# Attention and two expert layers: wider moving operands for the gate and for v, and products of ones around the first two tiles

## The chip, the cores and the metric

The kernel runs on one core of a Trainium2 chip. The time is the device time of one execution in microseconds (us). A core has a matrix engine (TensorE, in the rows PE for its products and PEld for the loading of its stationary operand), VectorE (DVE), ScalarE (ACT), GpSimd (POOL) and a queue for transfers (SP). TensorE's clock has two levels here, 1.2 GHz and 2.4 GHz; the rows give the granted share of the full one (0.50 or 1.00).

## The reference, cut to what matters

```
# attention: B, H, S, D = 4, 8, 768, 48; x is its result, 3072 rows of 384
for t in range(S):
    cur = einsum('bhd,bhe->bhde', u * k[:, :, t], v[:, :, t])
    y[:, :, t] = einsum('bhd,bhde->bhe', r[:, :, t], state + cur)
    state = w * state + einsum('bhd,bhe->bhde', k[:, :, t], v[:, :, t])
# first expert layer: 8 experts, each takes the 384 rows of largest logit (greedy)
logits = x @ w_gate                       # 384 x 8
out[mask] = relu(x[mask] @ w1[e]) @ w2[e]
# second expert layer: all rows through all 8 experts, weighted by a balanced softmax
out += P[:, e:e + 1] * (relu(x @ w1[e]) @ w2[e])
```

## The kernel before

The attention is computed in chunks: the 3072 rows are 24 tiles (`T`) of 128 rows, six (`C`) for each batch. Within a tile the recurrence is written as products: a tile's `scores` (128 x 128 for each of 8 heads, from `rkT`, which holds r and k turned and scaled by powers of w), masked to the strictly earlier rows by `mask`, times v; plus r times the `state` at the tile's start; plus each row's own term (`own`). `outer_of` makes what the tile adds to the state.

All engines run their own hand-written order, tied by semaphores. On TensorE the order of one step t is `scores_of(t)`, `outer_of(t)`, `turn_x(t - 2)` (three transposes of x), `y_of(t - 1)`, `gate(t - 3)` (the logits of a tile: three products of the turned x with `gate1`, 8 columns wide). After the loop come `turn_x` and `gate` of the last tiles and `y_of(T - 1)`: turn 22, gate 21, y 23, gate 22, turn 23, gate 23. Every product is in f32, and one f32 product is two LDWEIGHTS and two MATMUL instructions in the trace (a transpose is one of each). So a tile has 16 instructions for the scores, 8 for the outer products, 3 for the transposes, 8 with the state (96 columns), 16 with v (48 columns, L479) and 6 for the gate (8 columns, L496).

POOL makes the constants first (`ones_f`, `ident`, `ones_bf`, masks, zeros; each counts up `const_ready`, and POOL, DVE and PE wait for all `CONSTS`), then index tables, then for each tile `keys` (k_tok for the outer product), `scale_r`, `own_products`. DVE computes the powers of w (`decay`, `growth`), then for each tile `mask`, `scale_k`, `x_tile`, `next_state`, `own_rows`. Before tile 0 PE turns the table `growth_out` by four transposes (L503); DVE copies it to `growth_tok`, which `keys` needs. `keep_logits` on ACT copies the logits out of bank 7, for tiles 0 to 19 ahead of the end and for the last four at the end. y is summed in bank 4, columns 0 to 383; bank 7 holds only the logits in this stage, columns 0 to 191.

Then the next block begins: the search for the first layer's assignment (small products `count` and `step` between VectorE's steps) with the first layer's expert products filled in as soon as an expert's rows are known, and then the second layer's expert products, back to back.

Of the kernel before, what the change touches and what calls it, by code (L numbers as in the profile page):

```python
# [26 lines left out]
P = 128  # L27
# [37 lines left out]
def attention_moe_kernel(nc, shape, rk_turned, rkv_rows, w_cols, u_rows, moe_w_gate, moe_w1, moe_w2,  # L65
                         moe2_w_gate, moe2_w1, moe2_w2, out, x_dram):
    B, H, S, D = shape
    DM = H * D
    E = moe_w_gate.shape[2]
    F = moe_w1.shape[3]  # L70
    C = S // P
    T = B * C
# [4 lines left out]
    DT = DM // P  # L77
# [14 lines left out]
    SLOTS = 6  # L92
    assert S % P == 0 and D <= HW and DM % P == 0 and F % P == 0 and CAP % P == 0 and N % NT == 0

    with ExitStack() as whole:
        def sb(ctx, name, shape, dt=F32):
            return ctx.enter_context(nc.sbuf_tensor(name, shape, dt))
# [105 lines left out]

        with ExitStack() as early:
            x_rows = sb(early, "x_rows", [P, T, DM])
            gate1 = sb(early, "gate1", [P, DT, E])

            with ExitStack() as ctx:
# [21 lines left out]
                y_ps = banks[4][:, 0:DM]  # L231
                outer_ps = banks[5][:, 0:DM]
                xT_ps = banks[6][:, 0:DM]
                logit_ps = banks[7][:, 0:T * E]
                table_ps = banks[6]

                rkT_loaded = [sem(ctx, f"rkT_loaded{c}") for c in range(SLOTS)]
# [12 lines left out]
                logit_ready = sem(ctx, "logit_ready")  # L250
                dve_chain = sem(ctx, "dve_chain")
                same_set, logits_ahead = sem(ctx, "same_set"), sem(ctx, "logits_ahead")
                CONSTS = 8

                outers = [sum(1 for t in range(n) if t % C < C - 1) for n in range(T + 1)]
# [5 lines left out]
                with nc.Block() as block:  # L262
                    @block.sync
                    def _(sp):
                        def load_tile(t):

                            need(sp, x_ready, t - SLOTS + 1)
                            sp.dma_start(rkT[:, t % SLOTS], rk_turned[t]).then_inc(rkT_loaded[t % SLOTS], 16)
                            sp.dma_start(rows_in[:, t % SLOTS], rkv_rows[t]).then_inc(rows_loaded[t % SLOTS], 16)

                        def store_tile(t):
                            sp.wait_ge(x_ready, t + 1)
                            sp.dma_start(x_dram[t * P:(t + 1) * P, :], x_rows[:, t]).then_inc(x_stored, 16)

                        sp.dma_start(w_col[:], w_cols).then_inc(w_loaded, 16)
                        load_tile(0)
                        sp.dma_start(u_tok[:], u_rows).then_inc(u_loaded, 16)
                        load_tile(1)
                        load_tile(2)
                        sp.dma_start(gate1[:], moe_w_gate).then_inc(gates_loaded, 16)  # L280
                        sp.dma_start(gate2[:], moe2_w_gate).then_inc(gates_loaded, 16)
                        for t in range(3, SLOTS):
                            load_tile(t)
                        for t in range(SLOTS, T):
                            load_tile(t)
                            store_tile(t - SLOTS)
                        for t in range(T - SLOTS, T):
                            store_tile(t)

                    @block.gpsimd  # L290
                    def _(pool):
# [11 lines left out]
                                                pattern=[[1, P]], channel_multiplier=-1).then_inc(const_ready, 1)  # L303
                        nc.gpsimd.memset(state[:], 0.0).then_inc(const_ready, 1)
                        nc.gpsimd.memset(k_tok[:, :, :, D:HW], 0.0).then_inc(const_ready, 1)
                        pool.wait_ge(const_ready, CONSTS)

                        def numbers(out, pattern, base=0, down=0):
# [133 lines left out]
                    @block.tensor  # L442
                    def _(pe):
                        def scores_of(t):
                            pe.wait_ge(r_scaled, t + 1)
                            pe.wait_ge(k_scaled, t + 1)
                            need(pe, masked, 2 * (t - 1))
                            for q in range(HP):
                                for hh in range(2):
                                    part = slice(hh * HW, (hh + 1) * HW)  # L450
                                    last = nc.tensor.matmul(score_ps[t % 2][hh][:, q * P:(q + 1) * P], rkT[part, t % SLOTS, 1, q],
                                                            rkT[part, t % SLOTS, 0, q], start=True, stop=True)
                                    if q == HP - 1:
                                        last.then_inc(scored, 1)

                        def outer_of(t):
                            pe.wait_ge(k_tok_ready, outers[t + 1])
                            pe.wait_ge(rows_loaded[t % SLOTS], loads(t))
                            need(pe, state_ready, 2 * outers[t])
                            for q in range(HP):  # L460
                                last = nc.tensor.matmul(outer_ps[:, q * 2 * D:(q + 1) * 2 * D],
                                                        k_tok[:, t % 2, 2 * q:2 * q + 2, :].rearrange("p h d -> p (h d)"),
                                                        rows_in[:, t % SLOTS, 2, q * 2 * D:(q + 1) * 2 * D], start=True, stop=True)
                            last.then_inc(outer_ready, 1)

                        def y_of(t):
                            c = t % C
                            pe.wait_ge(rows_loaded[t % SLOTS], loads(t))
                            need(pe, x_ready, t)
                            if c > 0:  # L470
                                pe.wait_ge(state_ready, 2 * outers[t])
                            pe.wait_ge(masked, 2 * t + 2)
                            for q in range(HP):
                                if c > 0:
                                    nc.tensor.matmul(y_ps[:, q * 2 * D:(q + 1) * 2 * D], rkT[:, t % SLOTS, 0, q],
                                                     state[:, c % 2, q].rearrange("p h d -> p (h d)"),
                                                     start=True, stop=False, skip_group_check=True)
                                for h in (2 * q, 2 * q + 1):
                                    last = nc.tensor.matmul(y_ps[:, h * D:(h + 1) * D], scores[:, t % 2, h % 2, q],  # L479
                                                            rows_in[:, t % SLOTS, 2, h * D:(h + 1) * D],  # L480
                                                            start=(c == 0), stop=True, skip_group_check=True)
                            last.then_inc(y_ready, 1)

                        def turn_x(t):
                            pe.wait_ge(x_ready, t + 1)
                            need(pe, xT_ready, t)
                            for d in range(DT):
                                last = nc.tensor.transpose(xT_ps[:, d * P:(d + 1) * P], x_rows[:, t, d * P:(d + 1) * P], ident[:])
                            last.then_inc(x_turned, 1)

                        def gate(t):
                            pe.wait_ge(xT_ready, t + 1)
                            if t == AHEAD:
                                pe.wait_ge(logits_ahead, 1)
                            for d in range(DT):
                                last = nc.tensor.matmul(logit_ps[:, t * E:(t + 1) * E], xT[:, t % 2, d], gate1[:, d],  # L496
                                                        start=(d == 0), stop=(d == DT - 1), skip_group_check=True)
                            last.then_inc(logit_ready, 1)

                        pe.wait_ge(const_ready, CONSTS)  # L500
                        for q in range(HP):
                            pe.wait_ge(growth_out_ready, q + 1)
                            last = nc.tensor.transpose(table_ps[:, q * P:(q + 1) * P], growth_out[:, q], ident[:])  # L503
                        last.then_inc(table_turned, 1)
                        for t in range(T):
                            scores_of(t)
                            if t == 2:
                                pe.wait_ge(tables_ready, 1)
                                pe.wait_ge(gates_loaded, 32)
                            if t % C < C - 1:  # L510
                                outer_of(t)
                            if t > 1:
                                turn_x(t - 2)
                            if t > 0:
                                y_of(t - 1)
                            if t > 2:
                                gate(t - 3)
                        turn_x(T - 2)
                        gate(T - 3)
                        y_of(T - 1)  # L520
                        gate(T - 2)
                        turn_x(T - 1)
                        gate(T - 1)
# [1017 lines left out]
```

## Time and profile before

| | |
|---|---|
| time, three runs | 2110.52, 2200.01, 2113.72 us; median 2113.72 |
| the profiled execution's own time | 2112.88 us |
| its span, first to last instruction | 2111.2 us |
| mean granted TensorE clock over the span | 0.974 |
| PE busy, PEld busy | 2049.4 us (97%), 1877.4 us (89%) |
| DVE, ACT, POOL busy | 842.6, 520.4, 361.9 us |
| attention stage | about 0 to 151 us of the span |

Times in rows are microseconds from the span's start unless marked ns. "L479" is a line of the kernel. A row of a timeline merges neighbouring instructions of one kind: start, time from the first's start to the last's end, and their count. In brackets stands how long the engine was idle before, and what released it. The ends of matmuls are modelled, so starts are the better measure of their pace.

### The profile page before, as it was taken

To read this page: it belongs to the slowest core of one execution; us is meant where nothing else is said; L and a number is where in the kernel's file an instruction comes from. 1 tells how busy PE (TensorE), PEld (TensorE's weight loads), DVE (VectorE), ACT (ScalarE), POOL (GpSimd) and SP (SyncE) were. 2 spreads that over 40 slices of the span, in tenths; PEclk is the share of its full clock that TensorE was granted. 3 is DMA by queue.
4 is the path that set the end of the run, shared out by engine and by line. 5 is a ranking of instruction groups with operands and counts; after the bars stand their busy time and mean duration, and the time that the engine had idled before them with its cause. 6 is when DMAs were issued, how large, how long until landed. Compare 5 with 4: busy or idle time off the path is not lost.

```text
span 2111.2 us, 31403 instructions
## 1 busy us (share of the span) xinstructions
PE 2049.4 (97%) x12372; PEld 1877.4 (89%) x12372; DVE 842.6 (40%) x1710; ACT 520.4 (25%) x915; POOL 361.9 (17%) x395
## 2 busy tenths in 40 slices
PE   8984999999999999999999999999999999999998
PEld 7983888899989999899998999989999899998997
DVE  7767777852532323223232232322323223232232
ACT  4540322244221311222122122121311122122121
POOL 8732111265000300030011003000300030012101
PEclk9985988999999999999999999999999999999999
DMA  7721222333000100010001000000100010000000
GB/s 275 238 92 72 100 75 76 110 139 124 1 1 0 60 0 0 0 60 0 0 6 53 0 0 30 30 0 0 60 0 0 0 60 0 0 0 15 27 17 30
DMA packets 18687, 92.33 MB, mean 44 GB/s; under 512 B 2880, under 2 KB 6080, under 8 KB 14528
## 3 DMA queue, kind: packets, MB, share of 16 engines
q1 hardware_dynamic: 13248, 56.85, 7.6%
q0 software_dynamic: 5376, 34.61, 4.5%
q8 instruction: 43, 0.70, 0.1%
q14 instruction: 20, 0.16, 0.0%
HBM read 82.01 MB, written 9.44 MB: 43 GB/s over the span
## 4 chain that ended last, share of the span: by engine, by line
PE 87%; DVE 4%; issue 1%; POOL 1%; DMA 1%; ACT 0%; DVEq 0%; POOLq 0%
PE bank L705 83%; PE bank L802 2%; PE bank L752 1%; PE bank L822 1%; DMA x_in<-x_dram,home 1%; DVE reached L1171 0%; DVE w_lo L1099 0%; DVE slot L1068 0%; POOL x_in L1420 0%; PE bank L808 0%; DVE w_lo L1104 0%; PE bank L745 0%; DVE choice L165 0%; DVE best L145 0%; DVE moved L1189 0%
## 5 line engine op out<-in xcount | busy, mean ns | idle before, releaser
L705 PE MATMUL bank<-x_hi,w_hi 128*128 128x512 f32 (+1 forms) x1344 | 522.2, 389 | 3.0 <-DVE h_lo L1053 3.0
L705 PE MATMUL bank<-x_hi,w_lo 128*128 128x512 f32 (+1 forms) x1344 | 516.2, 384 | 0.0
L705 PE MATMUL bank<-x_lo,w_hi 128*128 128x512 f32 (+1 forms) x1344 | 516.2, 384 | 0.0
L705 PE MATMUL bank<-w_hi,h_hi 128*128 128x384 f32 x1536 | 514.0, 335 | 0.0
L705 PE MATMUL bank<-w_hi,h_lo 128*128 128x384 f32 x1536 | 513.7, 334 | 0.0
L705 PE MATMUL bank<-w_lo,h_hi 128*128 128x384 f32 x1536 | 513.4, 334 | 0.0
L986 ACT ACTIVATE h_hi<-bank 128x512 fp32r<-128x512 f32 x384 | 229.6, 598 | 1128.6 <-PE bank L705 1128.6
L1378 DVE SCALAR_TENSOR_TENSOR h_lo<-bank,h_hi 128x512 fp32r<-128x512 f32 x384 | 265.8, 692 | 547.2 <-ACT h_hi L986 547.2
L705 PEld LDWEIGHTS bank<-x_hi,w_hi 128*128 128x128 f32 x1344 | 254.5, 189 | 48.4 <-issue 3.3
L705 PEld LDWEIGHTS bank<-x_hi,w_lo 128*128 128x128 f32 x1344 | 254.4, 189 | 45.1
L705 PEld LDWEIGHTS bank<-x_lo,w_hi 128*128 128x128 f32 x1344 | 254.5, 189 | 44.0
L196 POOL TENSOR_TENSOR w_lo<-w_raw,w_hi 128x384 fp32r<-128x384 f32 x80 | 81.0, 1044 | 1238.4 <-ACT w_hi L184 1238.4
L1407 DVE SCALAR_TENSOR_TENSOR sums<-bank,weight,sums 128x384 f32 (+1 forms) x168 | 103.8, 618 | 467.9 <-PE bank L705 467.9
L705 PEld LDWEIGHTS bank<-w_hi,h_hi 128*128 128x128 f32 x1536 | 288.3, 188 | 1.9
L705 PEld LDWEIGHTS bank<-w_lo,h_hi 128*128 128x128 f32 x1536 | 288.3, 188 | 1.9
L705 PEld LDWEIGHTS bank<-w_hi,h_lo 128*128 128x128 f32 x1536 | 288.3, 188 | 0.0
L1332 DVE TENSOR_TENSOR x_lo<-x2T,x_hi 128x1536 fp32r<-128x1536 f32 x49 | 86.3, 1761 | 39.7 <-ACT x_hi L949 39.7
L202 POOL TENSOR_TENSOR w_lo<-w_raw,w_hi 128x384 fp32r<-128x384 f32 x88 | 87.4, 1028 | 66.3 <-ACT w_hi L190 62.8
L949 ACT ACTIVATE x_hi<-x2T 128x1536 fp32r (+1 forms) x49 | 72.4, 1477 | 0.0
L705 PE MATMUL bank<-h_hi,w_hi 128*128 128x384 f32 x192 | 70.8, 369 | 0.0
L802 PEld LDWEIGHTS bank<-choice,reached 128*16 128x16 bf16 x1344 | 38.7, 89 | 36.0 <-DVE reached L1171 15.1
L802 PE MATMUL bank<-choice,reached 128*16 128x8 bf16 x1344 | 45.1, 175 | 25.7 <-DVE reached L1171 25.2
(187 smaller groups left out, 1544.4 us busy)
## 6 DMA issues: line engine op xcount, KB each, us to landing
w_raw<-moe_w_dram SPq DMA_DIRECT2D x16, 1536.0 KB, 6.6
rows_in<-rkv_rows_dram SPq DMA_DIRECT2D x24, 576.0 KB, 5.0
rkT<-rk_turned_dram SPq DMA_DIRECT2D x24, 512.0 KB, 3.9
x_dram<-x_rows SPq DMA_DIRECT2D x24, 192.0 KB, 5.0
x_in<-x_dram,home POOLq DMA_INDIRECT x24, 3.3
out_dram<-sums,home POOLq DMA_INDIRECT x24, 2.5
w_raw<-moe_w_dram,w_row POOLq DMA_INDIRECT x16, 7.3
u_tok<-u_rows_dram SPq DMA_DIRECT2D x1, 192.0 KB, 5.0
```

The source lines that it names most:

```text
L196: nc.gpsimd.tensor_tensor(w1_lo[:, :, cols], w1_raw[:, :, cols], w1_hi[:, :, cols].bitcast(F32), ALU.subtract)\
L202: nc.gpsimd.tensor_tensor(w2_lo[:, f], w2_raw[:, f], w2_hi[:, f].bitcast(F32), ALU.subtract).then_inc(w2_lo_done, 1)
L705: done = nc.tensor.matmul(out_tile, a, b, start=first and n == 0, stop=last and n == len(terms) - 1, skip_group_check=True)
L752: last = nc.tensor.matmul(logits2_ps[:, j * E:(j + 1) * E], x2T[:, d, CAP * s + j * P:CAP * s + (j + 1) * P], gate2[:, d], start=(d == 0), ...
L802: last = nc.tensor.matmul(count_ps, reached[:, t], choice[:, :, t], start=(t == 0), stop=(t == T - 1))
L822: last = nc.tensor.matmul(home_ps, is_place[:, :, t], token_at[:, :, :, t].rearrange("p a s -> p (a s)"), start=(t == 0), stop=(t == T - 1))
L949: nc.scalar.activation(x_hi[:], x2T[:, :, bass.ds(NT * g, NT)], ACT.Copy).then_inc(chunk_hi, 1)
L986: nc.scalar.activation(h_hi[:, f], hidden_ps[f % 4][:], ACT.Relu).then_inc(h_hi4, 1)
L1332: nc.vector.tensor_tensor(x_lo[:], x2T[:, :, bass.ds(NT * g, NT)], x_hi[:].bitcast(F32), ALU.subtract)\
L1378: nc.vector.scalar_tensor_tensor(h_lo[:, f], hidden_ps[f % 4][:], 0.0, h_hi[:, f].bitcast(F32), ALU.max, ALU.subtract).then_inc(h_lo4, 1)
L1407: nc.vector.scalar_tensor_tensor(row, out_ps[j][:, 0:DM], share, row, ALU.mult, ALU.add).then_inc(row_summed, 1)
```

## The change

Four things are changed in the attention stage. `gate1` is 128 columns wide instead of 8 for each third; columns 8 to 127 are set to 1.0 by POOL, and the gate's products write 128 columns of bank 7, from column 8t on; tile t + 1 overwrites what lies beyond its own first column. The products with v read their 48 columns twice (a repeated read) and write them to their place and to the spare columns 384 to 431 of bank 4. `keep_busy(n)` issues n products of ones, bf16, 512 columns each, into bank 7: 16 as soon as `ones_bf` is set, 2 before and 2 behind `scores_of(0)`, 4 before and 2 behind `scores_of(1)`. And the transfer of `gate1` now lands in three pieces for each partition.

```
-            gate1 = sb(early, "gate1", [P, DT, E])
+            gate1 = sb(early, "gate1", [P, DT, P])
-                logit_ps = banks[7][:, 0:T * E]
+                logit_ps = banks[7]
-                CONSTS = 8
+                CONSTS = 9
-                        sp.dma_start(gate1[:], moe_w_gate).then_inc(gates_loaded, 16)
+                        sp.dma_start(gate1[:, :, 0:E], moe_w_gate).then_inc(gates_loaded, 16)
                         nc.gpsimd.memset(k_tok[:, :, :, D:HW], 0.0).then_inc(const_ready, 1)
+                        nc.gpsimd.memset(gate1[:, :, E:P], 1.0).then_inc(const_ready, 1)
+                        def with_spare(h):
+                            partitions = y_ps.ap[0]
+                            return bass.AP(y_ps.tensor, y_ps.offset + h * D, [partitions, [DM - h * D, 2], [1, D]])
-                                    last = nc.tensor.matmul(y_ps[:, h * D:(h + 1) * D], scores[:, t % 2, h % 2, q],
-                                                            rows_in[:, t % SLOTS, 2, h * D:(h + 1) * D],
+                                    last = nc.tensor.matmul(with_spare(h), scores[:, t % 2, h % 2, q],
+                                                            rows_in[:, t % SLOTS, 2, h * D:(h + 1) * D].unsqueeze(1).to_broadcast([P, 2, D]),
-                                last = nc.tensor.matmul(logit_ps[:, t * E:(t + 1) * E], xT[:, t % 2, d], gate1[:, d],
+                                last = nc.tensor.matmul(logit_ps[:, t * E:t * E + P], xT[:, t % 2, d], gate1[:, d],
+                        def keep_busy(n):
+                            for _ in range(n):
+                                nc.tensor.matmul(banks[7][:].rearrange("p (a b) -> p a b", b=P), ones_bf[:],
+                                                 ones_bf[:].unsqueeze(1).to_broadcast([P, 4, P]), start=True, stop=True,
+                                                 skip_group_check=True)
+
+                        pe.wait_ge(const_ready, 3)
+                        keep_busy(16)
                         pe.wait_ge(const_ready, CONSTS)
...
                         for t in range(T):
+                            if t < 2:
+                                keep_busy(2 + 2 * t)
                             scores_of(t)
+                            if t < 2:
+                                keep_busy(2)
```

## Rows read from the trace of the kernel before

**Rows 1.** The page: granted clock in 40 slices; the chain that ended last

```profile
PEclk9985988999999999999999999999999999999999
...
PE 87%; DVE 4%; issue 1%; POOL 1%; DMA 1%; ACT 0%; DVEq 0%; POOLq 0%
```

**Rows 2.** Windows: stretch, length, busy of PE, PEld, DVE, ACT, POOL; granted clock; DMA share; GB/s

```profile
0.00:22.00 22.00, 12.46 (x84) 10.87 (x84) 14.90 (x32) 5.64 (x17) 18.35 (x47) 1.00 0.82 314
22.00:140.00 118.00, 117.53 (x1173) 114.51 (x1173) 89.50 (x144) 67.18 (x259) 90.80 (x81) 1.00 0.61 209
140.00:142.00 2.00, 1.92 (x17) 1.83 (x17) 1.85 (x6) 0.91 (x4) 0.00 (x0) 0.95 0.28 99
142.00:151.00 9.00, 8.23 (x39) 7.74 (x37) 2.61 (x5) 2.02 (x8) 0.00 (x0) 0.50 0.06 23
```

**Rows 3.** Timeline of PE's products at the beginning

```profile
8.55 1.48 PE L503 MATMUL bank<-ident,growth_out 128*128 128x128 f32 x4 [8.55 <-ACT growth_out L556]
10.47 2.08 PE L451 MATMUL bank<-rkT 64*128 64x128 f32 x16 [0.44 <-DVE rkT L384]
12.48 2.02 PE L461 MATMUL bank<-rows_in,k_tok 128*128 128x96 f32 x8
...
20.57 1.16 PE L451 MATMUL bank<-rkT 64*128 64x128 f32 x16
22.10 1.10 PE L461 MATMUL bank<-rows_in,k_tok 128*128 128x96 f32 x8 [0.37 <-DVE state L424]
```

**Rows 4.** Timelines of POOL and, in the last row, DVE at the beginning

```profile
1.11 0.20 POOL L295 MEMSET ones_bf<- 128x128 bf16 x1
...
2.28 0.73 POOL L304 MEMSET state<- 128x768 f32 x1
...
11.01 1.00 POOL L335 TENSOR_TENSOR k_tok<-rows_in,growth_tok 128x384 f32<-128x384 f32 x1 [1.23 <-DVE growth_tok L390]
...
18.59 1.45 POOL L335 TENSOR_TENSOR k_tok<-rows_in,growth_tok 128x384 f32<-128x384 f32 x1
...
9.10 1.22 DVE L384 TENSOR_TENSOR rkT<-rkT,growth 128x512 f32<-128x512 f32 x1
```

**Rows 5.** Transfers by issue, 0 to 30 us: count, KB, us to landing

```profile
gate<-moe_w_gate_dram SPq DMA_DIRECT2D x2, 12.0 KB, 7.8
```

**Rows 6.** Timeline of the weight loads within y_of at the full clock

```profile
24.15 0.53 PEld L479 LDWEIGHTS bank<-rows_in,scores 128*128 128x128 f32 x4
24.60 0.30 PEld L475 LDWEIGHTS bank<-state,rkT 128*128 128x128 f32 x2
24.82 0.53 PEld L479 LDWEIGHTS bank<-rows_in,scores 128*128 128x128 f32 x4
```

**Rows 7.** Groups by line and shape, 23 to 141 us: busy, mean ns, idle before

```profile
L475 PE MATMUL bank<-state,rkT 128*128 128x96 f32 x152 | 31.2, 287 | 0.0
...
L496 PE MATMUL bank<-gate,xT 128*128 128x8 f32 x126 | 16.8, 254 | 0.0
```

**Rows 8.** Timeline of PE's products at the stage's end

```profile
139.77 0.80 PE L496 MATMUL bank<-gate,xT 128*128 128x8 f32 x6
140.66 0.55 PE L488 MATMUL bank<-ident,x_rows 128*128 128x128 f32 x3
...
141.63 0.59 PE L475 MATMUL bank<-state,rkT 128*128 128x96 f32 x2
...
145.86 0.98 PE L479 MATMUL bank<-rows_in,scores 128*128 128x48 f32 x4
```

**Rows 9.** Timeline of all engines after the last tile's y

```profile
146.98 0.56 DVE L409 TENSOR_TENSOR x_rows<-bank,own 128x384 f32<-128x384 f32 x1 [2.82 <-PE bank L479]
...
147.91 0.88 PE L488 MATMUL bank<-ident,x_rows 128*128 128x128 f32 x3
148.82 0.49 ACT L539 ACTIVATE xT<-bank 128x384 f32<-128x384 f32 x1 [5.44 <-PE bank L488]
149.37 1.45 PE L496 MATMUL bank<-gate,xT 128*128 128x8 f32 x6 [0.58 <-ACT xT L539]
150.85 0.25 ACT L542 ACTIVATE logits<-bank 128x32 f32<-128x32 f32 x1 [1.54 <-PE bank L496]
```

## The prediction

> **What bounds the kernel now.** I began with the page: the chain that ended last is 87% PE, and the clock line shows where TensorE does not have its full clock; the lowest are the third and fourth slice (106 to 211 us), the end of the attention stage and the search behind it [rows 1]. The change touches only the attention stage, 0 to 151 us of 2111.2, and nothing runs beside that stage that could end later: what it saves there moves all the rest forward, and the most it can give is bounded by the stage. The windows split it in three [rows 2]. From 22 to 140 us PE is busy 117.53 of 118 us at clock 1.00; there is nothing for it to wait for. From 142 to 151 the clock is 0.50, and PE is still busy 8.23 of 9. Up to 22 us PE is busy 12.46. The window calls its clock 1.00, but the durations contradict that: the 16 score instructions take 2.08 us at 10.47 and 1.16 us at 20.57 [rows 3]. 
>
> **The pace of the wide stage.** What does a product cost there? The weight loads give it: four loads for products of 48 columns at 24.15, two for products of 96 columns at 24.60, the next four at 24.82 [rows 6]. That is 0.45/4 = 0.112 us for 48 columns and 0.22/2 = 0.110 us for 96. The pace is that of loading 128 stationary columns; the moving columns hide beneath it. So the 16 x 24 = 384 instructions with v, going from 48 to 96 columns, I cost at nothing. For the gate's 6 x 24 = 144, going from 8 to 128, the nearest row is the transposes, 128 columns: three in 0.55 us, with a latency of about 0.28 us (a product's mean [rows 7]): (0.55 - 0.28)/2 = 0.13; six gate instructions take 0.80, (0.80 - 0.25)/5 = 0.11 [rows 8]. I take 0, and 0.02 x 144 = 3 us as the upper bound. Below nothing is excluded while the clock is full anyway: PE has no idle time there to fill. What the trace does not show is an output in two runs and a repeated read; their bounds are 0 and, above, the rival below.
>
> The Trainium skill, "TensorE: Matmul & The Clock Gate", section "Back-to-back issue gap", gives an isolated product N/2.4 + 2.5 ns, and says that in a stream of loads and products both set the pace. By the formula alone 48 to 96 columns is 20 ns more and 8 to 128 is 50 ns more, 384 x 20 + 144 x 50 = 15 us (an estimate from that page). The equal pace [rows 6] speaks for its second sentence and against the first, for 96 columns; for 128 no pitch within one full-width stream is shown but that of the transposes.
>
> **The beginning.** PE can start the products of ones when `ones_bf` is set, 1.31 us [rows 4]; 512 columns at 1.2 GHz are 0.43 us (512/1.2; a count, since no row has one), 16 of them 6.8 us, to 8.2 us. PE waited till 8.55 for `growth_out` [rows 3], so they are covered even if the clock never rises; and with 6.8 us of dense columns it should, before 8.2. The two before tile 0's scores (0.43 us at full clock) lie in the gap in front of 10.47, which DVE's `scale_k` sets (9.10 + 1.22), not PE. Then, warm: scores(0) 10.47 to about 11.6; two of ones; outer(0) must wait for `k_tok`, 11.01 + 1.00 = 12.01, so it gains 0.47 on its 12.48; ends about 13.0. Four of ones (0.86) end by 13.9, about when DVE, now earlier with `mask(0)` by the 2.08 - 1.16 = 0.9 us that the scores save, has k scaled for tile 1. Scores(1), two of ones, outer(1) from about 15.5, y(0) 16 x 0.112 = 1.8 us, scores(2) at about 18.2 instead of 20.57. There the next thing is late: outer(2) needs the third `k_tok`, and POOL, which is busy without a break from 11.01 on, finishes it at 18.59 + 1.45 = 20.04 [rows 4]. POOL's chain hangs on DVE's early part and is not moved by this change. Outer(2) starts at 20.05 instead of 22.10 [rows 3]: 2.05 us gained. Behind that PE bounds again, so it stays. Bounds: 1.0 (clock lost again in the gap around the table's transposes) and 2.9 (POOL's products shorter, 1.00 as at 11.01 instead of 1.45, since DVE disturbs them elsewhere, and PE ready earlier). The memset of 360 columns of `gate1` costs POOL half of the 0.73 us for 768 columns, 0.35; it lies before the index tables, and POOL idles 1.23 us before its first `k_tok`, which hides it; DVE and PE wait for the constants long after. Uncovered it would be 0.35. The gate's transfer, 12 KB, lands after 7.8 us, about 13 us [rows 5], and is waited for at tile 2 (18 us and later); three pieces in place of one delay it and tile 3's loads by less than that margin. I take 0.
>
> **The end.** Before, the clock falls just before 142 us (the window 140 to 142 has 0.95), after a stretch with two gates of 8 columns, the transposes and a short wait: few columns moved though PE was "busy" 1.92 of 2 us [rows 2, 8]. Afterwards those twelve gate instructions move 128 columns each and the v products 96, so the stretch looks like the scores and outer products of the middle, where the clock held. I expect it to hold to the end of the stage. Then, y(23): now 141.63 to 145.86 + 0.98 = 146.84, 5.21 us; at the full clock four groups of 0.67 (24.15 to 24.82) and 0.1 of latency, 2.78: gain 2.43. The last transposes 0.88 against 0.55, and they start 0.37 behind x (147.54 to 147.91, since gate 22 is still loading) against an estimated 0.1: gain 0.60. The last gate 1.45 against 0.80: 0.65. VectorE's 0.56 and ScalarE's 0.49 and 0.25 stay [rows 9]. Together 3.68 us. Bounds: 0 if the clock falls where it did, 3.7.
>
> **Sum.** 2112.88 - 2.05 - 3.68 = 2107.15 us against the profiled execution's own time, which is 0.8 us below the median of the three and between its 2110.52 and 2113.72. The run of 2200.01 is 87 us above: 22 tiles at half the clock would cost each 5 us more (a tile's y alone 2.43), 110 us. So I read it as a run in which the clock came up late in this stage. The change should remove such runs; that shows in the spread, not in the median.
>
> **Rivals.**
> A, the clock falls at the end all the same, for the wide columns add too little: only the beginning counts, 2112.88 - 2.05 = 2110.8. For it: PE's wait before the last transposes remains.
> B, the front gains nothing or half: the clock, raised early, is lost between the sixteen products and the transposes at 8.55, or POOL's chain slips by 1 us: 2107.15 + 1 to 2, or 2108.7. For it: between 7 and 10.47 PE has little but 4 transposes and two of ones.
> C, slower: the added columns are not hidden but lengthen the pitch. By the means, (287 - 254)/(96 - 8) = 0.375 ns a column [rows 7]; 384 x 48 x 0.375 = 6.9 us and 144 x 120 x 0.375 = 6.5 us: 2107.15 + 13.4 = 2120.5. It decides from 5.73 us/528 = 11 ns for each widened instruction. Against it: the equal pace [rows 6]. For it: output in two runs, repeated read and 128 full-width columns have no row. By the formula of the Trainium skill cited above it would be 2122.
> D, the change does nothing measurable in a normal run: the clock's later falls (slices 5 to 7 of the clock line) [rows 1] come at other moments and swallow it: 2113.
>
> **How the numbers follow.** Forecast 0.53, A 0.14, B 0.13, C 0.08, D 0.08, others 0.04 (half of them a before measured with runs like 2200 in it). The prediction is 2107. The two undisturbed runs differ by 3.2 us, and I take the later clock falls to move a run by 2 either way; with A and D that makes 2102 to 2115, leaving out C and the tails. A measurement of this kernel tells about 2% (42 us) from no change, and no case but the last reaches it: faster 0.03, same 0.94, slower 0.03.
>
> **What the profile would show.** Right: a first row of 512-column products from 1.3 us, whose members shorten from 0.43 to 0.22 us pitch; scores(0) in 1.16 us; outer(2) at about 20.05 with POOL as the releaser; v loads still 0.112 us apart; window 142 to 148 at clock 1.00; the first search step about 5.7 us earlier. Wrong: v or gate loads further apart than 0.12 us (C), or a stage that starts early but ends with 0.50 (A), or a second low stretch before 20 us (B).

## The result, and the profile after

| | before | changed |
|---|---|---|
| median of 16 executions each | 2114.05 us | 2108.7 us |
| lowest to highest | 2110.52 to 2219.19 | 2103.53 to 2112.86 |
| profiled execution, its span | 2112.88, 2111.2 | 2107.84, 2106.1 us |
| next block's first VectorE work | 151.44 us | 147.91 us |
| from there to the span's end | 1959.8 us | 1958.2 us |

The ratio is 0.9978, 95% interval 0.9969 to 0.9987: faster by 0.2%, within 2%. It is taken without the three executions of before above 2199 us; the changed kernel had none. The time came out near the 2107 forecast, but its parts did not all: the stage gave 3.53 us instead of 5.73, and 1.5 us came from behind it.

Windows of the changed kernel, columns as in [rows 2]:

```profile
0.00:22.00 22.00, 18.99 (x129) 12.09 (x129) 16.52 (x35) 7.60 (x26) 18.85 (x49) 1.00 0.91 334
22.00:140.00 118.00, 117.63 (x1157) 112.55 (x1156) 85.56 (x142) 65.39 (x251) 90.34 (x80) 1.00 0.61 205
140.00:142.00 2.00, 1.98 (x19) 1.79 (x18) 1.90 (x6) 0.97 (x5) 0.00 (x0) 1.00 0.29 102
142.00:151.00 9.00, 5.36 (x62) 4.73 (x60) 4.74 (x18) 4.83 (x9) 0.26 (x1) 0.97 0.07 24
```

The end now has its full clock: 1.00 and 0.97 where before had 0.95 and 0.50. The beginning, PE's timeline, answers to [rows 3]:

```profile
1.37 6.48 PE L507 MATMUL bank<-ones_bf 128*128 128x512 bf16 x16 [1.37 <-POOL ones_bf L295]
...
9.72 0.59 PE L507 MATMUL bank<-ones_bf 128*128 128x512 bf16 x2
10.25 1.16 PE L452 MATMUL bank<-rkT 64*128 64x128 f32 x16
11.34 0.61 PE L507 MATMUL bank<-ones_bf 128*128 128x512 bf16 x2
11.82 1.13 PE L462 MATMUL bank<-rows_in,k_tok 128*128 128x96 f32 x8
12.78 1.03 PE L507 MATMUL bank<-ones_bf 128*128 128x512 bf16 x4
...
19.96 1.10 PE L462 MATMUL bank<-rows_in,k_tok 128*128 128x96 f32 x8 [0.75 <-DVE state L425]
```

Scores(0) takes 1.16 us, so the clock is up before 10.25. Outer(2) starts at 19.96 instead of 22.10: 2.14 us gained. The two terms that I put at nothing were hidden here: setting `gate1`'s columns took POOL 0.39 us, yet its first `k_tok` came at 10.77 instead of 11.01, and the gate's transfer landed after 7.5 us instead of 7.8. Then the weight loads around a gate, first before, then after:

```profile
31.44 0.75 PEld L496 LDWEIGHTS bank<-gate,xT 128*128 128x128 f32 x6
32.21 0.97 PEld L451 LDWEIGHTS bank<-rkT 64*128 64x128 f32 x16
```

```profile
28.67 0.30 PEld L480 LDWEIGHTS bank<-state,rkT 128*128 128x128 f32 x2
28.89 0.53 PEld L484 LDWEIGHTS bank<-rows_in,scores 128*128 128x128 f32 x4
29.34 0.75 PEld L501 LDWEIGHTS bank<-gate,xT 128*128 128x128 f32 x6
30.21 0.97 PEld L452 LDWEIGHTS bank<-rkT 64*128 64x128 f32 x16
```

Inside y nothing changed: (29.34 - 28.89)/4 = 0.112 us for each load whose product is now 96 columns wide. Inside the gate's six neither, 0.75 us in both. But from the gate's first load to the first of the scores it is 0.87 us instead of 0.77. These 0.10 us come once a tile, behind every gate, and add up to what is missing: the last tile's scores start at 135.58 us, as against 135.68 before, so of the 2.1 us gained in front only 0.1 is left. The end, all engines, answers to [rows 8, 9]:

```profile
139.71 0.86 PE L501 MATMUL bank<-gate,xT 128*128 128x128 f32 x6
140.59 0.55 PE L493 MATMUL bank<-ident,x_rows 128*128 128x128 f32 x3
...
141.65 0.36 PE L480 MATMUL bank<-state,rkT 128*128 128x96 f32 x2
...
144.60 0.56 DVE L410 TENSOR_TENSOR x_rows<-bank,own 128x384 f32<-128x384 f32 x1 [0.50 <-PE bank L484]
145.22 0.55 PE L493 MATMUL bank<-ident,x_rows 128*128 128x128 f32 x3
145.80 0.49 ACT L556 ACTIVATE xT<-bank 128x384 f32<-128x384 f32 x1 [2.48 <-PE bank L493]
146.34 0.94 PE L501 MATMUL bank<-gate,xT 128*128 128x128 f32 x6 [0.58 <-ACT xT L556]
147.32 0.25 ACT L559 ACTIVATE logits<-bank 128x32 f32<-128x32 f32 x1 [1.02 <-PE bank L501]
```

From y(23)'s start to the last copy of logits it is 147.32 - 141.65 = 5.67 us, as against 150.85 - 141.63 = 9.22: 3.55 us less, and every product row in it is shorter at the full clock.

### The profile page after: what moved, and what is told of

Its sections match the earlier page's. It is cut to its first block, busy times and chain, and to the rows that moved or that the text cites. A ratio compares the mean times of both kernels' runs of the same rounds, so it can differ in the third digit from the quotient of the medians.

```text
span 2106.1 us, 31456 instructions
## 1 busy us (share of the span) xinstructions
PE 2051.0 (97%) x12398; PEld 1871.4 (89%) x12398; DVE 840.3 (40%) x1710; ACT 520.7 (25%) x915; POOL 362.3 (17%) x396
## 4 chain that ended last, share of the span: by engine, by line
PE 87%; DVE 4%; issue 1%; POOL 0%; DMA 0%; ACT 0%; DVEq 0%; POOLq 0%
PE bank L722 84%; PE bank L819 2%; PE bank L769 1%; PE bank L839 1%; DVE reached L1188 0%; DMA x_in<-x_dram,home 0%; DVE w_lo L1116 0%; DVE slot L1085 0%; PE bank L825 0%; PE bank L762 0%; DVE choice L165 0%; DVE w_lo L1121 0%; POOL x_in L1437 0%; DVE best L145 0%; DVE moved L1206 0%
```

## The experiments

My theory after the result: the products of ones give 2.1 us at the beginning, the wide operands 3.5 us at the end, and the gate's last wide product costs 0.10 us a tile, 2.0 us over 20 tiles, because the scores' weight loads, which go to half of the array's rows, wait for its columns. Rivals: v's output in two runs costs it; each wide product costs its share; or the products of ones disturb POOL and VectorE. Four kernels take the parts apart.

**e1: the products of ones alone.** v and the gate read and write as before.

```
-    matmul(with_spare(h), scores[...], rows_in[...].unsqueeze(1).to_broadcast([P, 2, D]), ...)
+    matmul(y_ps[:, h * D:(h + 1) * D], scores[...], rows_in[...], ...)
-    matmul(logit_ps[:, t * E:t * E + P], xT[:, t % 2, d], gate1[:, d], ...)
+    matmul(logit_ps[:, t * E:t * E + E], xT[:, t % 2, d], gate1[:, d, 0:E], ...)
```

> Only the products of ones; the gate's products write 8 columns and those with v 48, as before (gate1 keeps its spare columns, unused). Theory (the products of ones give the beginning, the wide operands give the end and cost the middle 0.10 us a tile because the half-array weight loads of the scores wait for the last wide gate product): outer(2) starts at about 20.0 us, the scores of full tiles follow each other by 5.73 us as before, the clock falls near 142 us as before, and the next block's first VectorE work starts at 151.44 - 2.1 = 149.3 us. Rival (the middle's 0.10 us comes from what the products of ones shift on POOL and VectorE): 5.83 us a tile, next block at about 151.3 us. Time about 2 us under before.

Measured: 5.73 us a tile, the next block at 149.00 us, median 2109.33 us, ratio 0.9988 (0.9973 to 1.0002). The clock fell at the end as before; windows:

```profile
140.00:142.00 2.00, 2.00 (x18) 2.00 (x18) 1.79 (x7) 2.00 (x9) 0.00 (x0) 0.89 0.32 111
142.00:149.00 7.00, 5.80 (x27) 5.30 (x26) 1.34 (x2) 0.81 (x4) 0.08 (x1) 0.50 0.08 28
```

So the 0.10 us is not the products' doing, and they do not hold the clock at the end. But the forecast for the beginning missed: outer(2) started at 20.73 us, not 20.0, although the clock was up. VectorE's first `scale_k` took 1.55 us instead of 0.93, so scores(0) started at 10.84. Of the stage's 2.44 us only 1.37 come from the beginning; the other 1.07 come at the end, where the clock fell in the middle of y(23) and not at its start.

**e2: the wide operands alone.**

```
-    pe.wait_ge(const_ready, 3)
-    keep_busy(16)
...
-        if t < 2:
-            keep_busy(2 + 2 * t)
         scores_of(t)
-        if t < 2:
-            keep_busy(2)
```

> Only the wide operands, no products of ones. Theory: the first three tiles at the 1.2 GHz level until a rise between 12 and 20 us, the scores of full tiles 5.83 us apart, clock 1.00 until behind the last gate, next block at 151.44 + 20 x 0.10 - 3.7 = 149.7 us. Rival: 5.73 us a tile, and next block at 147.8 us. Time about 2 us under before.

Measured: 5.83 us a tile, full clock through the last gate, next block at 149.98 us. Beginning as before: outer(1) at 16.75 us in 2.02 us, scores(2) at 20.51 in 1.16. Median 2110.03 us, ratio 0.9994 (0.9984 to 1.0004); the profiled execution itself took 2102.23, of which below. Both parts' stage gains, 2.44 (e1) and 1.46 us (e2), add up to 3.9, near the change's 3.53, but these sums are loose: e1's holds the 1.07 us from where the clock fell.

**e3: the gate narrow again, v wide.** Edit: the second pair of lines of e1.

> The change with the gate's products back at 8 columns; v stays wide. Theory: 5.73 us a tile, for the 0.10 us is the gate's, so y(23) starts 2.0 us earlier than in the changed kernel, near 139.6 us. If v's width alone holds the clock at the end, the next block starts at 147.91 - 2.0 = 145.9 us; if it needs the gate's columns, the clock falls near 142 us and it starts at about 149.3 us. Rival (v's output in two runs or its repeated read costs the 0.10 us): 5.83 us a tile.

Measured: 5.73 us a tile, y(23) from 139.59 us, and the clock stays up to the end with v's width alone:

```profile
138.00:145.80 7.80, 6.34 (x53) 5.83 (x52) 4.46 (x10) 3.07 (x12) 0.06 (x1) 1.00 0.15 54
```

Next block at 145.82 us, 2.09 before the changed kernel's. The 0.10 us is the gate's, and v's form costs nothing within y. It does cost where the scores come directly behind v, which happens only at tiles 2 and 3, before the first gate. The loads there, first before, then changed:

```profile
25.49 0.53 PEld L479 LDWEIGHTS bank<-rows_in,scores 128*128 128x128 f32 x4
26.07 0.97 PEld L451 LDWEIGHTS bank<-rkT 64*128 64x128 f32 x16
```

```profile
23.35 0.53 PEld L484 LDWEIGHTS bank<-rows_in,scores 128*128 128x128 f32 x4
23.97 0.97 PEld L452 LDWEIGHTS bank<-rkT 64*128 64x128 f32 x16
```

This is 0.58 us with 48 columns and 0.62 with 96: 0.04 us for 48 columns more. Median 2106.65 us, ratio 0.9976 (0.9962 to 0.999).

**e4: only the gate's third product narrow.**

```
+    wide = P if d < DT - 1 else E
-    matmul(logit_ps[:, t * E:t * E + P], xT[:, t % 2, d], gate1[:, d], ...)
+    matmul(logit_ps[:, t * E:t * E + wide], xT[:, t % 2, d], gate1[:, d, 0:wide], ...)
```

> The change with the third of the gate's three products (its last two instructions of six) back at 8 columns, which is what streams when the scores' half-array loads come. Theory: 5.73 us a tile, clock 1.00 to the end of the stage, next block at 145.9 us, time 2.0 us under the changed kernel, about 2107. Rival (each wide gate instruction costs its share of the 0.10 us): 5.80 us a tile, next block at 147.3 us.

Its weight loads at the place of those above:

```profile
29.35 0.75 PEld L502 LDWEIGHTS bank<-gate,xT 128*128 128x128 f32 x6
30.12 0.97 PEld L452 LDWEIGHTS bank<-rkT 64*128 64x128 f32 x16
```

0.77 us again, though four of the six are still 128 wide: 5.73 us a tile, clock 1.00 from 140 to 142 and to the end of the stage, next block at 145.81 us. So it is only what streams last that costs. Median 2105.94 us, ratio 0.9972 (0.9959 to 0.9984), the lowest of e1 to e4; the changed kernel's 0.9978 lies within that interval, so only the traces tell the two apart.

**e5: v narrow again, the gate wide.** Edit: the first pair of lines of e1.

> The change with v's products back at 48 columns and one output run; the gate stays 128 wide. Theory: 5.83 us a tile, as in the changed kernel. At the end: if the gate's width alone holds the clock, next block at 147.9 us; if v's is needed, the clock falls before the last y and it starts at about 151.3 us. Rival (v's form costs the 0.10 us): 5.73 us a tile.

Measured: 5.83 us a tile; the clock stayed at 1.00 to the end of the stage; next block at 148.46 us, 0.55 late against the forecast 147.9, because tile 0's scores started at 10.74 instead of 10.25 us. Median 2109.66 us. With e3: either width alone holds the clock at the end; both are not needed. In all eleven traces with a wide operand it stayed at 1.00 until behind the last gate; in the three with both narrow (before, e1, e10) it fell during y(23).

**e6: the sixteen products without the ten around tiles 0 and 1.** Edit: the last five lines of e2.

> The change with the sixteen products at the beginning and without the ten around tiles 0 and 1. Theory: those ten only fill gaps and hold the clock up; if the clock stays up without them, outer(2) starts at 20.0 us all the same and the time is that of the changed kernel; if it falls between 8 and 14 us, the scores of tiles 0 and 1 take 2.08 instead of 1.16 us and outer(2) starts up to 2 us later. Rival (the ten delay tiles 0 and 1): scores of tile 2 earlier than the changed kernel's 18.05 us by 0.4 us or more.

```profile
10.82 1.16 PE L452 MATMUL bank<-rkT 64*128 64x128 f32 x16 [0.93 <-DVE rkT L385]
12.41 2.02 PE L462 MATMUL bank<-rows_in,k_tok 128*128 128x96 f32 x8 [0.43 <-POOL k_tok L336]
14.37 2.08 PE L452 MATMUL bank<-rkT 64*128 64x128 f32 x16
...
18.19 3.62 PE L484 MATMUL bank<-rows_in,scores 128*128 128x96 f32 x16
21.74 2.08 PE L452 MATMUL bank<-rkT 64*128 64x128 f32 x16
```

The clock rose, fell again at 12.4 us and came back at 26.1 us. What rival B described is real: scores(2) at 21.74 us instead of 18.05, even later than before's 20.57, next block at 152.82 us, 1.4 behind before. The sixteen products alone gave nothing in this execution: the clock must be carried over the gap, not only raised. That they did harm is not shown, since e9 below, without any products of ones, had its clock only at 26.3 us too. (The median, 2109.38 us, is lower than this one's 2112.96; one trace shows one course.)

**e7: the gate 64 columns wide.** `gate1[:, d, 0:64]`, written to 64 columns.

> The change with the gate's products 64 columns wide. The gap from the last gate load to the first load of the scores was 0.213 us with 8 columns and 0.313 with 128. Theory (the last product's columns must stream out first, 0.83 ns each): 0.213 + 56 x 0.83 ns = 0.260 us, 5.78 us a tile. Rival (a fixed price of a product wider than the load's pace hides): 0.213 or 0.313 us.

```profile
30.10 0.75 PEld L501 LDWEIGHTS bank<-gate,xT 128*128 128x128 f32 x6
30.92 0.19 PEld L452 LDWEIGHTS bank<-rkT 64*128 64x128 f32 x2
```

0.82 us, between 0.77 and 0.87, and 5.78 us a tile (median 2106.77 us): the wait grows with the columns, (0.87 - 0.77)/120 = 0.83 ns each, and the 0.04 us for 48 columns behind v is the same price. The Trainium skill, "TensorE: Matmul & The Clock Gate", Part 3, "The mechanism", says that weight loads overlap running products only where the row groups differ; its first paragraph names a background weight buffer as another case. Here full-array loads and products overlap at 0.112 us whatever the width, so the "only" does not hold; the measurement decides. What waits in these traces is always the step from a full-array product to the scores' loads, while the step from v to the gate, both full-array, stays at 0.112 us with 96 columns too. That the 64 rows are the reason, and not something else about the scores, is inferred: no run has another step of this kind.

**What stands behind the stage.** Between the stage's end and the span's end the traces differ by more than the change moves: 1950.5 us (e2), 1958.2 (changed), 1959.7 (e4), 1959.8 (before), 1964.8 (e3). Their windows from 218 to 440 us, in the order e2, changed, before, e3:

```profile
218.00:440.00 222.00, 215.62 (x2011) 194.12 (x2010) 176.58 (x585) 65.90 (x104) 59.05 (x69) 0.98 0.29 100
```

```profile
218.00:440.00 222.00, 216.75 (x1978) 194.86 (x1979) 175.04 (x580) 64.65 (x101) 53.19 (x63) 0.95 0.28 95
```

```profile
218.00:440.00 222.00, 216.41 (x1988) 193.86 (x1988) 176.71 (x587) 63.87 (x102) 49.20 (x59) 0.94 0.27 93
```

```profile
218.00:440.00 222.00, 216.89 (x1943) 194.70 (x1943) 171.71 (x568) 63.08 (x101) 48.75 (x59) 0.91 0.25 86
```

The granted clock orders them. From 0.98 to 0.91 the part behind the stage grows by 14.3 us. All of it lies between the first and the last of the eight lists of rows: from list to list, start to start, it is 267.3 us (e2), 274.9 (changed), 276.5 (before) and 281.4 (e3), while from the next block's start to the first list it is 36.2 us, and from the last list to the end 1647.0 to 1647.2, in all four. Between the lists the traces have 30.5 us (e2) and 69.6 us (e3) at 0.50, so each us at 0.50 costs 14.1/39.1 = 0.36. (My forecast for e11 used 0.42, from the 7 and 41 us within 218 to 440 alone.) The code there is the same in all four; in which of its thin spots (a count, then a list's 24 products of 6 columns) the clock falls differs. Two kernels tried to change that, both on top of e4.

**e8: the lists' products wide.**

```
-    matmul(home_ps, is_place[:, :, t], token_at[:, :, :, t].rearrange("p a s -> p (a s)"), ...)
+    matmul(home_wide, is_place[:, :, t], token_at[:, :, :, t].rearrange("p a s -> p (a s)").unsqueeze(1).to_broadcast([P, 16, 2 * CT]), ...)
```

> The kernel of e4 and, in the first expert layer, the 24 products of each list of rows (6 columns, bf16) widened to 96 columns by reading the 6 columns sixteen times. After the attention stage the kernels so far take between 1950.5 us (2 short stretches at clock 0.50 between 218 and 440 us) and 1964.8 us (6 stretches); each such stretch begins behind a list's 24 products with a count's beside it. Theory: with 96 columns they no longer bring the clock down, the part behind the stage takes 1951 us or less, and the time is near 2098 us. Rival 1: the 24 products are longer (their pace is now 0.074 us each) and the clock falls as before: 2106 or more. Rival 2: what brings the clock down is the 8-column counts: stretches at 0.50 stay, 2103 to 2107.

Rival 1, and dearer than it said: 2127.9 us, ratio 1.0069 (1.0056 to 1.0082).

```profile
225.43 4.38 PE L841 MATMUL bank<-token_at,is_place 128*128 128x96 bf16 x24
229.51 0.67 PE L724 MATMUL bank<-x_hi,w_hi 128*128 128x384 f32 x1
```

From the list's start to the next expert product are 4.08 us; in e4, with 6 columns, 1.69 (223.25 to 224.94). 2.4 us more for each of eight lists are 19 of the 22 us lost against e4. The same 96 columns that are free with v cost 0.10 us each product here. TensorE's clock does not set this pace. The first list ran at a granted clock of 0.50 (from 182.0 to 186.0 us) and the seventh at 1.00 (from 447.4 to 451.4 us), in the same time:

```profile
182.01 4.00 PEld L841 LDWEIGHTS bank<-token_at,is_place 128*128 128x128 bf16 x24
447.44 4.00 PEld L841 LDWEIGHTS bank<-token_at,is_place 128*128 128x128 bf16 x24 [0.16 <-issue]
```

That leaves the reading of the columns, 24 elements apart instead of side by side; but list and v differ in type too, and no run changes the spacing alone.

**e11: the lists spread.** Three expert products that followed a list now stand between its products.

```
+    if t % 6 == 5 and t < T - 1 and between:
+        k = between.pop(0)
+        triples(s, k, k + 1)
```

> The kernel of e4; in the first expert layer the three expert products that followed a list's 24 products now stand between them (one behind every sixth), no product added, widened or removed. e8 showed that widening the list's products costs 2.4 us each time. Theory (the clock falls after the stretch in which a count and a whole list stand nearly side by side): fewer stretches at 0.50 between 218 and 440 us than e4's four (27 us together); each 10 us less at 0.50 gives back 4.2 us, so with none of them 2105.9 - 11 = 2095 us. Rival (the counts alone bring it down, or the list's later end delays the rows' transfer): 2104 to 2108 us.

> The kernel of e4 again, beside e11 on the same chip. Theory: next block at 145.8 us in its trace, median 2106 +- 1.5 us. Rival (its lead of 2.8 us over the changed kernel was a matter of the chip): 2108.5 us.

On one chip, 12 executions each: e11 median 2104.11 us (2101.06 to 2115.26), e12 2107.09 (2103.82 to 2111.32). The traces have clock 0.98 (e11) and 0.95 (e12) from 218 to 440 us, 10 and 24 us at 0.50. The 2095 us that I forecast for no such stretch did not come. But seven of e11's executions lie below 2104.3 and five above 2111.6, and its ratio to before, 0.9989 (0.9971 to 1.0008), is no better than e12's 0.9981 (0.9969 to 0.9993). That it helps is open: e2's trace, without it, has only 7 us. e12's next block stood at 146.47 us, not 145.8: 5.73 us a tile again, but tile 0's scores started at 10.74 us, not 10.25, since VectorE's first `scale_k` took 1.49 us, in e4's trace 0.69. Its median held within the forecast's 1.5 us; its ratio does not tell it from the changed kernel's 0.9978.

**e9 and e10: e2 and e1 again, for more executions.**

> The kernel of e2 again, for more executions. Of the kernel before, 11 of 68 executions took 2165 us or longer. Theory (those are executions in which the clock does not rise until late in the attention stage; either the products of ones or the wide operands raise it in time): none of these, beside some of the kernel before. Rival (only the products of ones help): about one in six above 2150 us.

> The kernel of e1 again, for more executions. Theory: none above 2150 us. Rival (the narrow operands of the middle let the clock fall in some executions, and only the wide ones help): about one in six above 2150 us.

Medians 2109.09 and 2108.99 us, ratios 0.9983 (0.9974 to 0.9993) and 0.998 (0.9971 to 0.999). None of these 23 executions was above 2115 us, but of before's 23 beside them the highest took 2116.53, so they say nothing of which part helps. Over all measurements, 12 of 114 executions of the kernel before took 2165 us or more, of all changed versions 0 of 130. Beside e1 and e2 it was 5 of before's 27. That ten executions of one part show none is then chance one time in eight, (22/27)^10 = 0.13, so whether either part alone is enough stays open. In e9's trace the clock, without products of ones, rose only at 26.3 us (next block 153.09). In e10's it fell once more from 10.9 to 14.3 us, although all 26 products of ones were there:

```profile
10.29 1.57 PE L452 MATMUL bank<-rkT 64*128 64x128 f32 x16
```

Outer(2) started at 21.02 us. Of the ten traces with all 26 products this is the only such fall, so they make the early clock likely, not certain.

## Why the prediction was right, and where it was not

- **Beginning, 2.05 us: right, with some luck.** 2.14 at outer(2). The next thing late was misnamed: not POOL's `k_tok` (18.74 + 1.00 = 19.74 us in the changed kernel) but VectorE's state of tile 1, 0.2 later. So VectorE's length counts: with 0.69 to 0.93 us for the first `scale_k` outer(2) started at 19.95 to 19.97 us (changed, e3, e4, e8), and with 1.48 to 1.65 us (e1, e5, e7, e11, e12; the same 26 products, the clock up) at 20.62 to 20.79, a gain of only 1.3 to 1.5. The bound of 1.0 for a clock lost in the gap (rival B) was apt: e6 shows the loss without the ten products, and e10, with them, gained 22.10 - 21.02 = 1.08.
- **Wide operands cost nothing in the middle: half right, and the step that failed.** The pace of v's products stayed 0.112 us, as forecast. For the gate I gave 0, with up to 3 us as the bound. It cost 0.10 x 20 = 2.0 us; e3 and e4 take it away, e7 halves it. I costed the pace within a stream and not the change from one kind of product to the next. Rival C had the direction, but by another mechanism and for both operands, 13.4 us.
- **End, 3.68 us: right** in size (3.55) and cause (clock 1.00 until the last gate). Rival A fell; e3 and e5 show a margin.
- **Sum.** The stage gave 2.1 - 2.0 + 3.5 = 3.5 us instead of 5.7. The profiled execution's further 1.5 us came from the clock behind the stage, the effect that I gave 2 us either way. That it covered most of the stage's missing 2.2 us was luck. The medians differ by 5.35 us, the ratio says 4.7 us (2.7 to 6.6 by its interval), so the size forecast is not excluded, but the traces give the stage 3.5.
- **The executions above 2165 us: the forecast that they go held.** Their cause is argued, not shown, since none was traced: the one of 2219.99 us has a mean granted clock of 0.992, against 0.974 in the profiled one, although it is slower. A stretch ahead of the first clock record counts as 1.00. The profiled one has 2 x 0.026 x 2111 = 110 us recorded at 0.50, 75 of them from 141.8 us on, the end of the stage and the search; the slow one only 2 x 0.008 x 2220 = 36 us. So its first record, the first rise, probably came behind the search, and the clock was down through the whole attention stage. It is not the typical one: the eight others on record, of 2165.9 to 2203.08 us, have 0.974 to 0.979, as the quick ones have. If theirs is the same cause, their rise came late within the stage.

## What to carry to other kernels

Where weight loads set the pace, wider moving operands are free inside a stream of equal products, but look at what comes behind the last one: the step from full-array products to the scores' 64-row loads waited for its columns, and one narrow product at the end of the group removed the wait (e4: 2.1 us off the stage at no loss of clock). Filling that raises the clock must also bridge the gap to the real work, and even then it can fall once (e10). And when a change is worth a few us in two thousand, compare in the traces the place where it acts: the rest of this kernel moves by 14 us from one execution to another with the same code, and the stage itself does too (e2 and e9, one kernel, have the next block at 149.98 and 153.09 us). What repeats in every trace here is the middle's step, tile after tile.

## What the runs showed of the hardware that I had not expected

- From full-array products to the scores' 64-row weight loads the wait is 0.83 ns for each column of the last product (0.77, 0.82, 0.87 us with 8, 64, 128 columns behind the gate, 0.58 and 0.62 with 48 and 96 behind v).
- 96 columns of bf16 read 24 elements apart, in place of 6, took 24 products from 1.69 to 4.08 us, at clock 0.50 as at 1.00, while 96 instead of 48 f32 columns side by side took no time.
- The same code behind the stage took 1950.5 to 1964.8 us, in step with the time at clock 0.50: 7 to 41 us of it from 218 to 440 us. In the search before the first list a low clock showed no such price: 36.2 us in every trace, with 33 to 36 us of it at 0.50.
- VectorE's first `scale_k` took 0.69 us in one trace (e4) and 1.49 in another of the same kernel (e12), and the stage's end moved by 0.66 us with it. Its cause is open.
